# The plain pair behind a run of seven-product pairs: order of its results, waits by quarter, place of the extra sum

**Profiler page.** The page is one execution under the profiler, slowest core; times in us unless marked ns, Lnnn a source line. Parts: engine busy times, 40 slices in busy tenths (PEclk is TensorE's granted clock), DMA queues, the critical chain, the costliest instruction groups (busy, mean ns, idle before and its releaser), DMA issues.

```text
span 991.5 us, 15503 instructions
## 1 busy us (share of the span) xinstructions
PE 978.0 (99%) x5678; PEld 932.2 (94%) x5678; DVE 631.6 (64%) x1017; ACT 427.2 (43%) x723; POOL 651.4 (66%) x658
## 2 busy tenths in 40 slices
PE   8999999999999999999998999999999999999998
PEld 8999999889999999999997999999899999999997
DVE  6888888964545578756783555555555555555555
ACT  6777777884536345354432723333221113011110
POOL 5955665699988786987759998999911332431111
PEclk9999999999999999999999999999999999999999
DMA  7344444517869777647662646776885665665531
GB/s 212 94 149 142 143 143 118 217 65 257 304 224 346 301 277 266 233 160 305 258 231 82 261 159 254 282 295 238 339 302 199 213 226 201 229 246 203 191 117 64
DMA packets 50796, 211.85 MB, mean 214 GB/s; under 512 B 22688, under 2 KB 24736, under 8 KB 36384
## 3 DMA queue, kind: packets, MB, share of 16 engines
q1 hardware_dynamic: 50496, 210.62, 59.0%
q10 hardware_dynamic: 224, 0.23, 0.1%
HBM read 148.44 MB, written 62.39 MB: 213 GB/s over the span
## 4 chain that ended last, share of the span: by engine, by line
PE 93%; DVE 3%; POOL 2%; issue 1%; ACT 1%; DVEq 0%; POOLq 0%; ACTq 0%
PE ab_ps L919 18%; PE y_ps L969 15%; PE d_ps L919 12%; PE y_ps L965 11%; PE b_ps L919 7%; PE num_ps L836 6%; PE proj_ps L736 5%; PE y_ps L940 5%; PE kv_ps L757 5%; PE a_ps L919 5%; PE q_tr_ps L818 2%; PE b_ps L940 2%; POOL x L461 1%; PE a_ps L940 1%; DVE den L1279 1%
## 5 line engine op out<-in xcount | busy, mean ns | idle before, releaser
L435 POOL TENSOR_TENSOR g_split<-hid,g_split 128x384 fp32r<-128x384 f32 x128 | 126.6, 1023 | 212.6 <-ACT g_split L1188 212.5
L919 PE MATMUL ab_ps<-x_ops,up_w 128*128 128x384 f32 x1140 | 216.6, 335 | 1.0 <-DVE hid L1394 1.0
L919 PEld LDWEIGHTS ab_ps<-x_ops,up_w 128*128 128x128 f32 x1140 | 199.7, 188 | 2.9 <-DVE hid L1394 1.7
L1435 DVE TENSOR_TENSOR x<-y_ps,x 128x384 f32<-128x384 f32 (+1 forms) x194 | 119.5, 619 | 105.0 <-PE y_ps L965 48.7
L969 PE MATMUL y_ps<-dn_w,g_split 128*128 128x512 f32 x648 | 150.0, 390 | 0.0
L969 PEld LDWEIGHTS y_ps<-dn_w,g_split 128*128 128x128 f32 x648 | 121.3, 188 | 24.9 <-issue 0.2
L919 PE MATMUL d_ps<-x_ops,up_w 128*128 128x384 f32 x720 | 144.1, 334 | 0.0
L965 PE MATMUL y_ps<-g_split,dn_w 128*128 128x384 f32 x672 | 120.6, 337 | 6.1 <-DVE x L1435 5.7
L919 PEld LDWEIGHTS d_ps<-x_ops,up_w 128*128 128x128 f32 x720 | 126.5, 188 | 0.0
L965 PEld LDWEIGHTS y_ps<-g_split,dn_w 128*128 128x128 f32 x672 | 118.0, 190 | 7.0 <-DVE x L1435 6.3
L1394 DVE TENSOR_TENSOR hid<-ab_ps,hid 128x384 f32<-128x384 f32 x114 | 63.6, 558 | 80.8 <-PE ab_ps L919 80.5
(11 more groups left out here) (105 smaller groups left out, 1673.8 us busy)
## 6 DMA issues: line engine op xcount, KB each, us to landing
up_w<-up_kept SPq DMA_DIRECT2D x40, 1792.0 KB, 7.9
up_kept<-up_w SPq DMA_DIRECT2D x20, 1792.0 KB, 9.1
dn_w<-dn_kept SPq DMA_DIRECT2D x28, 1024.0 KB, 4.8
dn_kept<-dn_w SPq DMA_DIRECT2D x14, 1024.0 KB, 6.6
d_raw<-w_out SPq DMA_DIRECT2D x20, 512.0 KB, 5.0
dn_w<-sum_kept SPq DMA_DIRECT2D x10, 1024.0 KB, 7.2
sum_kept<-x SPq DMA_DIRECT2D x12, 512.0 KB, 4.0
q_in<-q_t SPq DMA_DIRECT2D x8, 576.0 KB, 4.0
```

The source lines that it names most:

```text
L435: nc.gpsimd.tensor_tensor(g_split[:, q % 2, 1, at, :], hid[:, u % 3, at, :], g_split[:, q % 2, 0, at, :].bitcast(F32), ALU.subtract).then_ ...
L919: mm = nc.tensor.matmul(bank[side(u)], up_w[u % 3][:, wp, a, k * P:(k + 1) * P], x_ops[:, i, xp, k, :], start=i < 3 and k == 0 and m == 0, ...
L1435: nc.vector.tensor_tensor(to, of, to, ALU.add).then_inc(y_summed, 1)
```

**Old kernel.**

| what | before |
|---|---|
| time, median of 3 runs | 994.36 us (993.57 to 994.44) |
| profiled execution's own time | 993.32 us |
| its span | 991.5 us |
| TensorE (PE) busy | 978.0 us, 99% |
| VectorE (DVE) busy | 631.6 us, 64% |
| ScalarE (ACT) busy | 427.2 us, 43% |
| GpSimd (POOL) busy | 651.4 us, 66% |
| chain that ended last | PE 93%, DVE 3%, POOL 2%, issue 1%, ACT 1% |

**Task.**

```python
def phi(x):
    proj = np.einsum('bhsd,df->bhsf', x, w_phi)
    proj = proj - np.max(np.abs(proj), axis=-1, keepdims=True)
    return np.concatenate([np.exp(proj), np.exp(-proj)], axis=-1)
# q, k, v: 4 x 8 x 576 x 64
kv = np.einsum('bhsf,bhsd->bhfd', phi(k), v)
num = np.einsum('bhsf,bhfd->bhsd', phi(q), kv)
den = np.einsum('bhsf,bhf->bhs', phi(q), phi(k).sum(axis=2))[..., None] + 1e-06
x = (num / den).transpose(0, 2, 1, 3).reshape(2304, 512)
h = np.maximum(x @ w_in, 0.0)            # 512 -> 2048
x = (h * h) @ w_out                      # 2048 -> 512
out = (1 / (1 + np.exp(-(x @ w_gate))) * (x @ w_val)) @ w_out2   # 512 -> 1536 -> 512
```

**Patch.** In the first plain pair behind the seven-product pairs (`seven(q - 1)`), the results are taken in another order, that of the quarters: first the quarter that lacks nothing, then the three in the order in which the extra sum is added. VectorE waits for the extra sum of a result's own quarter in place of all three. The extra sum's own order is changed to match. The tops of this pair wait for the first four steps of the last seven-product pair (two operands, whose memory they take over) in place of all fourteen, and the rests for the first eight; with this order of results the down projection wants all four rests at its start. `put_together` stands ahead of the differences. In the second pair of a run of seven-product pairs, VectorE makes the last hidden sum of the pair before it after the fourth combination, not the second.

```diff
         def result(q, n):
 
+
+            if seven(q - 1):
+                return (0, 1, 4, 5, 6, 7, 2, 3)[n]
             count = YN if q < Q2 else ON
...
                 pool.wait_ge(g_hi, 2 * plains(q) + j // 2 + 1)
+                if seven(q - 1) and j == 0:
+                    pool.wait_ge(y_done, y_before(q - 1) + 8)
                 if seven(q - 2) and not seven(q - 1) and j == 0:
...
                 pool.wait_ge(y_summed, y_before(PAIRS[0] * blk + SEVENS[blk]))
-                for i, th in ((0, 1), (1, 0), (1, 1)):
+                for i, th in ((0, 1), (1, 1), (1, 0)):
                     c = rows_of(blk, i, th)
...
                     if blk + 1 < 2 * NB:
+                        if seven(n) and not seven(n + 1):
+                            put_together(blk)
                         for i in differences_beside(blk, p):
                             differ(blk + 1, i)
-                    if seven(n) and not seven(n + 1):
-                        put_together(blk)
...
-                pe.wait_ge(g_lo, 4 * plains(q) + 2)
+                pe.wait_ge(g_lo, 4 * plains(q) + (4 if seven(q - 1) else 2))
...
                 if seven(q - 1):
-                    act.wait_ge(y_done, y_before(q))
+                    act.wait_ge(y_done, y_before(q - 1) + 4)
                 elif q >= 2:
...
                     if seven(q - 1):
                         dve.wait_ge(y_summed, y_before(q))
-                        dve.wait_ge(c_set, 3 * seven_blocks(blk + 1))
+                        if n >= 2:
+                            dve.wait_ge(c_set, 3 * seven_blocks(blk) + n // 2)
+                    elif seven(q - 2):
+                        dve.wait_ge(y_summed, y_before(q))
                     else:
...
                         combine(n, i)
-                        if i == 1 and q < Q2 and seven(q - 1):
+                        if i == (3 if p == 1 else 1) and q < Q2 and seven(q - 1):
                             last_hidden_sum(q - 1)
```

**Forecast.** TensorE was taken to bound the kernel, busy 978.0 of the span's 991.5 us. 994.36 - 5.7 (gaps in the plain down projection) - 1.0 (gaps in the up projection) = 987.7 us, range 986.7 to 989.6.

**Outcome.** The edit saved 0.78% of the run time.

| | before | after |
|---|---|---|
| time, median of 4 runs | 993.97 us (993.03 to 994.44) | 986.05 us (985.84 to 986.63) |
| ratio | | 0.9922 (95% interval 0.9905 to 0.994) |
| profiled execution: time, span | 993.32 us, 991.5 us | 986.12 us, 984.3 us |
| TensorE busy in the span | 978.0 us | 976.0 us |

The change makes the kernel 7.9 us faster by the medians and 7.2 us by the two profiled spans. TensorE's busy time fell by 2.0 us, though its instructions are the same 5678: that part of the gain is not idle time at all.

A forecast was written before the change was run, and what follows sets the result against it.

The forecast's parts named there:

- the chain on GpSimd: Plain down projection: tops and rests come sooner, extra sum goes ahead of the differences and ends about 522.7, before TensorE stops.
- both stalls of the plain pair: TensorE's two gaps in the plain down projection after the seven-product pairs, the longer 4.7 us, close whole: minus 5.7 us.
- the hidden sum: Up projection: moved two combinations later, the last hidden sum no longer blocks VectorE; two gaps of about 0.5 us go, minus 1.0.
- The way to the other side: Moved-back sum starves each first seven-product pair's last product, four rests hold the down projection: about 996 us; slower 0.02.
- 5.7 + 1.0 us: Gain forecast from TensorE's gaps: 5.7 us in the plain down projection, 1.0 us in the up projection.
- keeps step: After the plain pair: differences end about 4.4 us earlier than the sum did, so GpSimd's next work stays level with TensorE.

**Why the prediction was right in direction and too small in size.**

**What was forecast and what came.** The forecast was 987.7 us, 6.7 us off the time before, with 986.7 as the low end of the range; measured were 986.05 us, 7.9 us off (ratio 0.9922, 0.9905 to 0.994). Faster was right, and so was the mechanism by which the stalls close; the price of the stalls and what the closing would cost further on were wrong, and the time fell below the range.

**Main cause.** GpSimd gets the rests of the first plain pair earlier, since the tops and rests now wait for the seven-product steps that use their memory and not for all fourteen. In block 2 the rests start at 510.93 instead of 517.56 us and the extra sum at 514.84 instead of 525.62, so TensorE's stall of 4.72 us at that pair disappears. This part of the change alone took the kernel from 993.44 to 987.72 us (ratio 0.9942, 0.9927 to 0.9957).

**Right: the chain on GpSimd, and that both stalls of the plain pair would go whole.** The forecast had the extra sum end ahead of TensorE's stop; it ends 0.8 us before TensorE even begins the pair (520.28 and 521.03). One step came out a little otherwise: the rests were to end before the seven products do, and end about 1 us after them (514.87 and 513.91), which held the extra sum back by about 0.3 us and cost TensorE nothing.

**Right: the hidden sum.** Moved two combinations back, it no longer holds VectorE, and both stalls of 0.5 us go. Alone this gave 992.72 us beside 993.44, too little to tell by time (ratio 0.9997, 0.9984 to 1.0011); its trace has TensorE 1.06 us earlier at block 2's first plain pair. The way to the other side that the forecast named, a starved last product and a down projection held by the four rests, about 996 us, did not come: the changed kernel has no wait of TensorE between 330 and 520 us, and both plain pairs begin without one.

**Failed: the sum, which priced each stall at the length of its wait.** The forecast took 5.7 + 1.0 us. By the start times of the stages the four stalls of 0.50, 0.93, 0.52 and 4.72 us gave back 0.79, 1.22, 0.78 and 6.49 us, 9.28 in all. A short one cost 0.26 to 0.29 us more than its wait. The long one cost 1.77 us more, nearly all of it clock: behind it the granted clock was 0.50 for about 3.3 us, and the rest of the pair, 30 matmuls, took 6.80 us; behind a stall of 0.9 us, with the clock at 1.00, the same 30 took 5.30. That some matmuls ran at half speed could be read ahead of the change: the plain down projection's matmuls in the first MLP had a median of 334 ns, a mean of 337, and 688 at the highest.

**Failed: that GpSimd "keeps step" with TensorE.** The extra sum and the differences did end about 4 us earlier relative to the pair, as forecast, but TensorE gained 9.18 us up to the end of that pair and GpSimd less: the load of the down weights of block 2's last plain pair, which queues behind transfers that wait for GpSimd's weights, was issued at 551.52 instead of 558.29 us, 6.77 earlier. TensorE had about 1.1 us to spare at that load before (it landed at 568.6, TensorE was ready at 569.7); now it waits 1.2 us there, and that stretch gives back 1.43 us. With that one load moved ahead of those transfers, the wait is gone and the stretch is 1.43 us shorter (985.41 us in all). The Trainium skill, "DMA: Bandwidth & Descriptors", section "Anatomy of one DMA — SWDGE (gpsimd) path", says that any semaphore wait happens on the issuing sequencer before the dispatch; the trace agrees for this queue of SyncE, as the load, whose buffer was free at 545 us, was issued behind two others that waited until 550.6.

**Given back elsewhere.** 0.15 and 0.12 us in the seven-product pairs, and 0.55 us in the second MLP, of which 0.4 is a new wait of TensorE for VectorE. There a product of VectorE took 1.61 us where it took 0.96 before. Why is open: GpSimd's sum beside it took 1.27 us, but in the kernel before the same sum took 1.29 beside the product of 0.96.

**The account.** 0.17 (ahead of the change) + 9.28 - 0.27 - 1.43 - 0.55 = 7.20 us, the difference of the two spans. Taken off the forecast's 994.36 us, these 7.2 would have given 987.2, inside the range: the dearer stalls and what was given back nearly cancel. The medians differ by 7.9, and the rest lies, as far as the record shows, in the executions of the kernel before. The low clock behind the stall cost 1.5 us in the profiled one and 2.5 us in an execution with the same stall and the hidden sum moved. Of 57 later executions of the kernel before, 33 had a mean granted clock of 0.998 and took 992.83 to 993.71 us, 22 had 0.996 or 0.997 and took 993.95 to 994.70 (two took over 1000); the profiled one, with 0.998 and 993.32 us, is one of the cheaper, while the median of four, 993.97, lies between the groups. The four executions of the changed kernel behind its 986.05 us all show 1.000. That the groups differ by the clock behind this one stall is inferred from these figures, as no dearer execution of the kernel before has a trace; if so, the low clock, which the forecast put at nothing, is also what carried the time below the range.

**Why the parts don't add.** Ordered results with a wait for each quarter close both stalls of the plain pair just as well, and yet alone they took 994.43 us beside 993.44: GpSimd is no earlier, the load lands at 568.9, and TensorE stands 5.27 us in front of block 2's last pair, with the low clock behind it, and 0.92 us in front of block 1's second plain pair. The sum put ahead of the differences, alone, cut the long stall to 0.9 us, met a new one of 4.0 us at the same load, and took 994.28. With the ordered results and that load moved ahead, TensorE stood 2.93 us until that pair's rests were there, and the time was 992.08. So both the load's place in the queue and GpSimd's own lateness held TensorE, and of the parts only the one that starts GpSimd sooner kept its gain. The early rests alone leave a stall of 0.6 us at block 2's first plain pair and the two of the hidden sum; in the whole change these are gone, the wait for the down weights is 1.2 in place of 0.3 us, and 987.72 becomes 986.05. How much of these last 1.7 us each of the other parts brings on top of the early rests, no run shows.

**What to carry to other kernels.**

Closing a stall of the bounding engine pays only as far as its suppliers move too: look at the next place where it meets them and read how much it has to spare there (about 1.1 us in this kernel), before the stall's length is booked as gain. Of several edits that close the same gap, prefer the one that starts the supplier sooner over the one that lets the consumer wait for less. Price a stall of TensorE from the next stage's start and not from its wait alone: 0.26 to 0.29 us came on top of a short one here, and behind those of 2.9 to 5.3 us the low clock cost another 1.5 to 2.8.

**What the runs showed of the hardware.**

The clock's cost behind a stall did not follow the stall's length. Behind waits of 2.93, 3.96, 4.72 (twice), 5.19 and 5.27 us, TensorE's following matmuls took 2.8, 1.7, 1.5, 2.5, 1.5 and 2.6 us longer than at the full clock; behind waits of 0.9 to 1.2 us the granted clock stayed at 1.00. And a load of 1 MB issued right behind a load of 0.5 MB and a store of 1.8 MB took 10.3 us to land, where the median of its kind is 4.8.
